# Attention products on 64x64 tiles of the TensorE array, with padded, joined loads two chunks ahead

**Trace summary.** How to read it: one execution, slowest core, us unless ns; L and a number is a source line. 1 busy time by engine, 2 the same in 40 slices (tenths; PEclk the granted TensorE clock), 3 DMA queues, 4 the chain that set the end, 5 groups by cost and what they waited for, 6 DMA issues and landing times.

```text
span 878.5 us, 16856 instructions
## 1 busy us (share of the span) xinstructions
PE 847.5 (96%) x5278; PEld 769.3 (88%) x5278; DVE 407.2 (46%) x827; ACT 247.2 (28%) x514; POOL 406.3 (46%) x315
## 2 busy tenths in 40 slices
PE   5999999899999999999999999999999999999996
PEld 4988888789999999999988999999999999999995
DVE  7888778635543543534335553333333333333221
ACT  3333323122122212221223432223222233232221
POOL 7777887317666644528002333423433422523433
PEclk9999999999999999999999999999999999999999
DMA  6878697453535425173111000100100100000100
GB/s 184 245 224 235 194 247 216 146 188 109 189 111 187 133 94 188 46 260 109 47 55 46 19 19 10 46 19 10 46 18 1 50 22 0 36 0 0 37 1 36
DMA packets 48991, 83.96 MB, mean 96 GB/s; under 512 B 6816, under 2 KB 27040, under 8 KB 48544
## 3 DMA queue, kind: packets, MB, share of 16 engines
q1 hardware_dynamic: 35808, 60.59, 22.7%
q10 hardware_dynamic: 10048, 13.04, 4.6%
q0 software_dynamic: 3072, 9.46, 2.9%
HBM read 65.92 MB, written 17.15 MB: 95 GB/s over the span
## 4 chain that ended last, share of the span: by engine, by line
PE 78%; issue 12%; POOL 5%; DVE 2%; DMA 1%; SPq 1%; ACT 0%; POOLq 0%; DVEq 0%; ACTq 0%
PE bank L1494 10%; PE bank L1496 10%; PE bank L1495 10%; PE bank L1606 6%; PE bank L1608 6%; PE bank L1607 5%; PE bank L1625 5%; PE bank L1627 5%; PE bank L1626 5%; PE bank L1519 3%; PE bank L1414 2%; PE bank L1439 2%; POOL glo L734 2%; PE bank L1425 2%; PE bank L1380 2%
## 5 line engine op out<-in xcount | busy, mean ns | idle before, releaser
L734 POOL TENSOR_TENSOR glo<-gf,ghi 128x512 fp32r<-128x512 f32 x96 | 124.1, 1292 | 301.4 <-ACT ghi L1323 301.3
L1104 DVE TENSOR_SCALAR he<-he 128x512 f32<-128x512 f32 x96 | 41.0, 427 | 238.7 <-ACT he L1341 238.6
L1341 ACT ACTIVATE he<-bank 128x512 f32<-128x512 f32 x96 | 57.3, 597 | 251.3 <-PE bank L1608 251.3
L1625 PE MATMUL bank<-wout_hi,ghi 128*128 128x384 f32 x376 | 126.5, 336 | 0.3 <-issue 0.3
L1627 PE MATMUL bank<-wout_hi,glo 128*128 128x384 f32 x376 | 126.6, 337 | 0.0
L1626 PE MATMUL bank<-wout_lo,ghi 128*128 128x384 f32 x376 | 126.4, 336 | 0.0
L1606 PE MATMUL bank<-x2hi,win_hi 128*128 128x512 f32 x288 | 116.0, 403 | 0.1
L1608 PE MATMUL bank<-x2hi,win_lo 128*128 128x512 f32 x288 | 113.1, 393 | 0.0
L1607 PE MATMUL bank<-x2lo,win_hi 128*128 128x512 f32 x288 | 111.9, 389 | 0.0
L1494 PE MATMUL bank<-w_sb,hThi 128*128 x248 | 86.7, 350 | 3.0 <-DVE hTlo L966 1.8
L1495 PE MATMUL bank<-w_sb,hThi 128*128 x248 | 84.0, 339 | 0.0
(11 more groups left out here) (228 smaller groups left out, 1504.8 us busy)
## 6 DMA issues: line engine op xcount, KB each, us to landing
w_raw_up<-w SPq DMA_DIRECT2D x12, 768.0 KB, 6.3
w_raw_down<-w SPq DMA_DIRECT2D x12, 768.0 KB, 6.8
w_raw<-w SPq DMA_DIRECT2D x24, 256.0 KB, 4.2
y_rows<-ye ACTq DMA_DIRECT2D x31, 192.5 KB, 2.5
xg<-x_sorted ACTq DMA_DIRECT2D x30, 193.0 KB, 2.7
k_in<-kT SPq DMA_DIRECT2D x48, 96.0 KB, 3.2
r_in<-rT SPq DMA_DIRECT2D x48, 96.0 KB, 3.4
kn_in<-kn SPq DMA_DIRECT2D x24, 192.0 KB
```

Of the source, the lines that this page charges most:

```text
L734: pool.tensor_tensor(glo[f % GS][:, :], gf[f % 2][:, :], ghi[f % GS][:, :].bitcast(F32), ALU.subtract).then_inc(s.g_lo, 1)
L1341: act.activation(he[f % 2][:, :], bank[1 + f % 2][:, :], ACT.Exp).then_inc(s.exp_done, 1)
L1625: pe.matmul(to, ghi[f % GS][:, rows], wout_hi[:, f, :], start=(f == 0), stop=False)
```

**Starting point.**

| what | value |
|---|---|
| time, median of 3 runs | 878.89 us (878.85 to 878.94) |
| profiled execution: its own time | 880.22 us |
| profiled execution: span | 878.5 us |
| granted TensorE clock, mean | 0.994 of full speed |
| TensorE busy | 847.5 us (96%) |
| VectorE busy | 407.2 us (46%) |
| ScalarE busy | 247.2 us (28%) |
| GpSimd busy | 406.3 us (46%) |
| DMA moved | 83.96 MB, mean 96 GB/s |

**Reference program.**

```python
for t in range(S):                      # S = 768, D = 48
    kt, vt, rt = k[:, :, t], v[:, :, t], r[:, :, t]
    cur = einsum('bhd,bhe->bhde', u * kt, vt)
    y[:, :, t] = einsum('bhd,bhde->bhe', rt, state + cur)
    state = w[..., None] * state + einsum('bhd,bhe->bhde', kt, vt)
x = y as rows (B*S, H*D)
x = moe(x)          # softmax gate, one of 8 experts per row, relu between two products
out = elu(x @ w_in) @ w_out
```

**Patch.** The state is kept as 48x48 blocks, two heads above each other, without the zero blocks, and `old` and `own_sum` use 48x48 weights in four tiles of the array, 64 rows by 64 columns, at different positions. `heads` cuts each head's keys in two halves of 64 columns, which doubles its products. The order of the heads in the output is turned (`HEADS`), and the weights behind are turned with it on the host. The ageing of the state moves from ScalarE and VectorE to TensorE (`old_sums`, a product with a diagonal tile that accumulates onto `new_sums`), and ScalarE copies the sum out of PSUM. The state is not computed behind a batch's last chunk, and k's rows aren't loaded for it.

r, k and vT of a chunk come as one load of 112 partitions, with zeros stored in DRAM between the two halves; k's and v's rows come as another. Both have three buffers and are issued two chunks ahead. The memsets of pads go. The order on TensorE and VectorE within a chunk changes, and the low parts of the last four weight pieces are made after the attention's scatters (`LATE`).

```diff
+LATE = 3 * NC + 2
+HEADS = [2 * (2 * (q % 2) + (j + q // 2) % 2) + q // 2 for q in range(G) for j in range(2)]
+LS = 3
+R = 64 + DH
...
+        rkv_in = [ins(f"rkv_in{i}", [R, 3, G, C], F32) for i in range(LS)]
+        knv_in = [at(f"knv_in{i}", [P, 2, D], F32) for i in range(LS)]
...
+            def load_columns(n):
+                if n >= LS:
+                    sp.wait_ge(s.scaled, 2 * (n - LS) + 2)
+                    sp.sem_inc(s.sp_turn, 1)
+                    sp.wait_ge(s.rk_done, n - LS + 1)
+                    sp.sem_inc(s.sp_turn, 1)
+                    sp.wait_ge(s.own_done, n - LS + 1)
+                sp.dma_start(rkv_in[n % LS][:, :, :, :], rkv[n]).then_inc(s.rkv_in[n % LS], 16)
+            def load_rows(n):
+                if n >= LS:
+                    if (n - LS) % NC < NC - 1:
+                        sp.wait_ge(s.kn_done, sums(n - LS) + 1)
+                        sp.sem_inc(s.sp_turn, 1)
+                    sp.wait_ge(s.y_psum, n - LS + 1)
+                first = 1 if n % NC == NC - 1 else 0
+                sp.dma_start(knv_in[n % LS][:, first:, :], knv[n, :, first:, :]).then_inc(s.knv_in[n % LS], 16)
...
             for n in range(NT):
-                if n < NT - 1:
-                    load_rk(n + 1, (n + 1) % 2, n == 0)
-                if n:
-                    load_v(n, n % 2, n < 2)
+                if n < NT - 2:
+                    load_columns(n + 2)
+                    load_rows(n + 2)
...
@@ VectorE, per chunk
-                        scale(n + 1, (NC // 2) * b + (c + 1) // 2, (c + 1) % 2, False)
-                    mask(n, c % 2, fresh and c < 2)
-                        next_state(b, c)
-                        logits(n - 1, (c - 1) % NC)
-                    own_term(n, (NC // 2) * b + c // 2, c % 2)
-                    x_columns(n, c % 2, fresh and c < 2)
+                    mask(n)
+                    own_term(n)
+                        scale(n + 1)
+                        logits(n - 1, c - 1)
+                    x_columns(n)
...
@@ ScalarE
-                for g in range(G):
-                    last = act.activation(aged[:, g, :, :], state[c % 2][:, g, :, 0:DH], ACT.Copy, scale=decay[:, g:g + 1])
+            def keep_state(n):
+                act.wait_ge(s.sums_done, sums(n) + 1)
+                for half in range(2):
+                    rows = slice(64 * half, 64 * half + DH)
+                    act.activation(state[(n + 1) % 2][rows, :, :], ps_m[half][rows, :, :], ACT.Copy).then_inc(s.state_done, 1)
...
@@ TensorE
+            def tiles():
+                for p in range(G // 2):
+                    for j in range(2):
+                        for half in (j, 1 - j):
+                            yield 2 * p + (half + j) % 2, half, p, slice(64 * half, 64 * half + DH), slice(64 * j, 64 * j + DH)
...
                 for g in range(G):
-                    for half in range(2):
-                        rows = slice(64 * half, 64 * half + DH)
-                        last = pe.matmul(ps_s[half][:, g, :], k_s[slot][rows, g, :], r_s[slot][rows, g, :], start=True, stop=True)
+                    for j in range(2):
+                        for half in range(2):
+                            rows, cols = slice(64 * half, 64 * half + DH), slice(64 * j, 64 * j + 64)
+                            last = pe.matmul(ps_s[half][cols, g, :], k_s[slot][rows, g, cols], r_s[slot][rows, g, :], start=True, stop=True)
...
-                for g in range(G):
-                    last = pe.matmul(ps_c[:, g, :], spread_u[:, g, :], rk[slot][:, g, :], start=True, stop=True)
+                for g, half, p, rows, cols in tiles():
+                    last = pe.matmul(ps_c[half][cols, p, :], spread_u[rows, g, :], rk[slot][rows, g, :], start=True, stop=True)
...
+            def new_sums(n):
+                        last = pe.matmul(ps_m[half][64 * half:64 * half + DH, g, :], kn_s[k % 2][:, cols], v_in[n % LS][:, cols],
+                                         start=(g == 0), stop=True, skip_group_check=True)
+            def old_sums(n):
+                        last = pe.matmul(ps_m[half][rows, g, :], ageing[rows, g, :], state[n % 2][rows, g, :],
+                                         start=False, stop=True, skip_group_check=True)
+            def old(n):
+                pe.wait_ge(s.state_done, 2 * sums(n))
+                pe.wait_ge(s.xT_done, n)
+                for g, half, p, rows, cols in tiles():
+                    last = pe.matmul(ps_y[half][cols, p, :], state[n % 2][rows, g, :], r_s[n % 2][rows, g, :],
+                                     start=(p == 0), stop=False, skip_group_check=True)
...
+            def chunk(n):
+                b, c = n // NC, n % NC
+                if 0 < c < NC - 1:
+                    old_sums(n)
+                heads(n)
+                if n == 0:
+                    tables()
+                if c:
+                    old(n)
+                own_sum(n)
+                if n:
+                    rows_logits(n - 1)
+                else:
+                    new_sums(n)
+                inside(n)
+                if n + 1 < NT and (n + 1) % NC < NC - 1:
+                    new_sums(n + 1)
```

More of the change, by code:

```diff
@@ L136, in build @@
         rows_gate = at("rows_gate", [P, G, 2 * DH + E], F32)
-        warm = at("warm", [P, 1], F32)
-        halves = at("halves", [P, P], F32)
-        spread_u = at("spread_u", [P, G, P], F32)
+        zero = at("zero", [P, 1], F32)
+        spread_u = at("spread_u", [P, G, DH], F32)
+        ident_d = at("ident_d", [P, DH], F32)
+        ageing = at("ageing", [P, G, DH], F32)
         maskf = at("maskf", [P, C], F32)
         ins, ins_end = arena(nc, keep_end())
[L142 to L150, removed]
-        assert ins_end() <= low_end()
-        k_s = two(at, "k_s", [P, G, C])
-        rk = two(at, "rk", [P, G, C])
-        kn_s = two(at, "kn_s", [P, H, 64])
+        xhi_first_at = ins_end()
+        rkv_in = [ins(f"rkv_in{i}", [R, 3, G, C], F32) for i in range(LS)]
+        r_in, k_in, vT_in = ([t[:, i, :, :] for t in rkv_in] for i in range(3))
+        k_s = two(ins, "k_s", [R, G, C])
+        assert ins_end() <= low_end()
+        knv_in = [at(f"knv_in{i}", [P, 2, D], F32) for i in range(LS)]
+        kn_in, v_in = ([t[:, i, :] for t in knv_in] for i in range(2))
+        r_s = two(at, "r_s", [R, G, C])
+        rk = two(at, "rk", [R, G, C])
+        kn_s = two(at, "kn_s", [P, D])
         am = two(at, "am", [P, G, 2, C])
[L156 to L159, removed]
+        own = two(at, "own", [R, G, C])
+        xT = two(at, "xT", [R, G, C])
+        state = two(at, "state", [P, G, DH])
         lgt = at("lgt", [P, NC, E], F32)
@@ L268, in build @@
         assert last_raw_end() == raws_end()
-        bank = [ctx.enter_context(nc.psum_tensor(f"bank{i}", [P, 512], F32)) for i in range(8)]
+        banks = [ctx.enter_context(nc.psum_tensor(f"bank{i}", [P, 2, 512], F32)) for i in range(4)]
+        bank = [banks[i // 2][:, i % 2, :] for i in range(8)]
         def view(b, n, lo=0):
@@ L386, in build @@
             out_step = sem("out_step")
[L388 to L391, removed]
+            rkv_in = [sem(f"rkv_in{i}") for i in range(LS)]
+            knv_in = [sem(f"knv_in{i}") for i in range(LS)]
+            vT_first = sem("vT_first")
             xg_in = [sem(f"xg_in{i}") for i in range(XG)]
@@ L413, in split_now, with lows_now, sums @@
             return {FIRST + 2: [n - 2, n - 1], NT - 1: [n - 1, n]}.get(n, [n - 1])
+        def lows_now(n):
+            return [m for m in split_now(n) if m < LATE]
+        def sums(n):
+            return (NC - 1) * (n // NC) + n % NC
         block = ctx.enter_context(nc.Block())
@@ L443, in load_v @@
[L443 to L466, removed]
+            load_rows(0)
+            sp.dma_start(rkv_in[0][:, 2, :, :], rkv[0, :, 2, :, :]).then_inc(s.vT_first, 16)
@@ L535, in _ @@
             pool.memset(wpow[:, 0, :, :], 1.0).then_inc(s.wpow_ok, 1)
[L536 to L537 removed]
+            pool.memset(zero[:, :], 0.0)
             pool.memset(u_in[:, :], 0.0)
@@ L626, in batch @@
                     if not (last and c == NC - 1):
-                        products(n + 1, (NC // 2) * b + (c + 1) // 2, (c + 1) % 2, fresh and c == 0)
-                    for m in split_now(n):
+                        products(n + 1)
+                    for m in lows_now(n):
                         first_experts(m)
@@ L696, in _ @@
                 scatter_x(B - 1, c, B)
+            for m in range(LATE, 4 * PIECES):
+                first_experts(m)
             def expert_split(e, u):
@@ L765, in link @@
                 dve.wait_ge(s.tables, step[0])
[L769 to L774, removed]
             dve.memset(am[0][:, :, :, :], 0.0).then_inc(s.blocks_ok, 1)
@@ L1374, in heads @@
+            def heads(n):
+                slot = n % 2
                 pe.wait_ge(s.scaled, 2 * n + 2)
-                if not fresh:
+                if n:
                     pe.wait_ge(s.masked, 2 * n)
```

(61 more changed lines are left out.)

296 lines of the change are left out of this document (133 added, 163 removed).

**Outcome.** The edit cost 2.7% of the run time.

| | before | after |
|---|---|---|
| median of all runs | 878.91 us | 903.63 us (900.99 to 908.54) |
| ratio | | 1.027, interval 1.024 to 1.030 |
| profiled execution: its own time, span | 880.22, 878.5 us | 901.78, 900.1 us |
| granted TensorE clock, mean | 0.994 | 0.963 |
| DMA moved | 83.96 MB | 85.65 MB |

The kernel became 24.7 us slower. The first product of the experts starts at 175.78 us where it started at 158.88, and some 5 us more are lost just behind it; from 200 us on the two kernels run alike.

The account below looks back on a forecast made before the run. TensorE was taken to set the attention's end, with DMA close behind: 5.2 us a chunk saves 12 us, earlier loads some 5, the shorter start 3 to 4, together about 20 us; 859 us, range 849 to 872.

Parts of the forecast that it names:

- the 20 us of gain that were forecast: Attention stage: 12 us from shorter chunks, some 5 from earlier loads, 3 to 4 from the start; together about 20 us.
- The products become shorter, a TensorE chunk of 5.0 us: TensorE in attention: four 64x64 tiles side by side take about 0.8 us off a 5.76 us chunk.
- The strongest way to the other side: Attention: four tiles run only two at a time, a chunk takes some 6.6 us, kernel 889 us; slower had chance 0.10.
- the 5.2 of the sum: Attention: time taken per chunk, 5.2 us, giving 22 x 0.56 = 12 us.
- Earlier loads give back some 5 of the 9 us of waits: Attention: loads issued earlier recover some 5 us of 4.60 us for v's rows and 4.7 us TensorE idle.
- the 4.60 us near the start: Attention, near the start: stretch counted as lost to loading v's rows, 4.60 us.
- ScalarE loses four scalings: Attention: the change relieves ScalarE of four scalings; no time of its own was given.
- The DMA engines leave 5.1 us a chunk: Attention's steady stretch: 4.8 us of DMA per chunk, about 7% more with padding, 5.1 us less what longer packets save.
- The start is 3 to 4 us shorter: Start of the kernel: fewer memsets and loads issued at once give back 3 to 4 us.

**Why the prediction was wrong.**

The prediction was 859 us, faster, in a range of 849 to 872; the time is 903.6 us, 2.7% slower. The main cause of the outcome is the order of the load queue. Each 256 KB piece of expert weights was issued behind the deep loads for two chunks ahead and so left one chunk later than before. ScalarE, which makes the high parts of these pieces, waited 67 us for them instead of 21, GpSimd waited 42 us instead of 16 for ScalarE, and what stood behind on either engine came late. With the pieces issued ahead of those loads the changed kernel took 885.4 us, 18 us less; with the pieces delayed by a chunk, and nothing else, the kernel before took 903.6 us, as much as the whole loss. The two do not have to agree: 6.5 us of the changed kernel's loss, and the 20 us of gain that were forecast, must come from the points below, as far as they were found.

- "The products become shorter, a TensorE chunk of 5.0 us": right, and more than forecast. A free chunk takes 4.69 us, for 5.76 before, although the token rows behind the small tiles take 1.07 us for 0.87, which the sum left out. Four 64x64 tiles do run side by side: two groups of 0.92 and 0.91 us take 0.44 each. The strongest way to the other side, that tiles run only two at a time, did not happen; the kernel is slower by a way that I had not named. But a chunk took 6.77 us on average and not the 5.2 of the sum, since most chunks do not run freely.
- "Earlier loads give back some 5 of the 9 us of waits": this step failed. I counted the loads that became earlier and did not ask what they pushed back in the same queue. The waits for v's rows went, and 46 us of new waits for weights came on ScalarE. The 9 us were too many as well: the 4.60 us near the start are the length of a transfer, and TensorE was busy for 4.59 us of it. All that TensorE waited for v's rows between 15 and 152 us in the kernel before is 4.5 us, in three waits:

```profile
PE bank L1401 <- DMA v_in<-vn: 4.5, 3, 2.0
```

- "ScalarE loses four scalings", taken as pure relief: this step failed too. ScalarE's copy of the state now stands between the state's sum and the own term, because both use PSUM banks 6 and 7. A late piece thus stops TensorE in the same chunk: 2.30 us at 31.77 us, until ScalarE's copy is out, and 10.0 us in all in front of the own term. This link is not the only way to lose the time: with the token rows put ahead of the own term nothing waited for the copy there, and the kernel took 906.2 us.
- Not in the sum at all: TensorE's clock. Between 50 and 147 us it was granted 0.75 to 0.77 on average, that is about half of the time at the lower of its two levels, 1.2 GHz, and a group of 1.07 us takes up to 1.98 us there. The gaps precede these stretches, and with the pieces early the clock is 0.92 to 0.95. Gaps are not the whole of it: the kernel before with late pieces had TensorE as idle (28.91 for 28.99 us busy of 34), at 0.95. With wide products for the scores, half as many, the clock came back only in part (0.77 to 0.85 in the three stretches). Which product or gap makes the difference stays open, and so does what the clock costs here: the kernel before lost the same time with late pieces at 0.92 to 1.00.
- "The DMA engines leave 5.1 us a chunk": not what limited. They were less busy than before (0.71 for 0.81 between 84 and 126 us). Later, with the other costs out, loading seven eighths less of the weights gained 2.3 us, and taking the padding away gained nothing.
- "The start is 3 to 4 us shorter": wrong. The own term of chunk 0 waited for u and the gate's weights, which landed at 13.5 us among the larger loads, and the scores of chunk 1 began at 19.7 us for 16.2. Issuing these constants first did not make the kernel faster (886.1 us against 876.1 without it), so what the start costs in the end is open.
- Two parts of the change that I read past. The low parts of the last four pieces, made behind the attention on GpSimd, held a VectorE instruction on 8 elements of each partition for 5.60 us and TensorE 4.8 us longer than before; their old order alone gave 2.4 us of the median, and 7.3 us with the pieces early. And the routing's small tables went from PSUM to SBUF: with that alone the kernel before took 886.8 us, 8 us more, as instructions of 0.2 us took 1.3 us beside GpSimd's. The Trainium skill says under SBUF — State Buffer, "SBUF: two separate sides", that VectorE instructions with two SBUF inputs contend with GpSimd instructions that read SBUF, and that the loser waits; the traces here agree: beside GpSimd's work 0.20 us with one input in PSUM and 1.23 to 2.94 us with both in SBUF.

With the pieces early, the low parts made where they were before and the tables in PSUM the change is level with the kernel before (876.1 us). The costs do not simply add: the single ones (18.2, 2.4 and 8 us) sum to more than 24.7 us, and a part of each hides behind the others. With wide products for the scores, the routing's steps moved and the pieces one chunk earlier still, the kernel takes 871.9 us, 0.992 of before (0.990 to 0.995). So the best form that was found is 7 us ahead, not 20, and a part of these may belong to the routing's new place, which was not tried on the kernel before.

**What to carry to other kernels.**

When loads are moved forward in a queue, list what shares the queue and when each of those transfers now leaves; price the engine that waits for them and everything that stands behind it. Follow such a piece until the path closes on the queue again: here piece, ScalarE, GpSimd, next loads, next piece. When work moves to another engine, ask what that engine waits for just before it, since what stands behind a wait comes late with it. Before a stretch of a transfer is booked as lost, look how long the engine that sets the end really waited for it. Keep the small operands of a busy VectorE in PSUM where GpSimd works at the same time.

**What the runs showed of the hardware.**

- Four tiles of 64x64 work at the same time with float32 operands: 16 records of 48x48 weights and 128 columns take 0.44 us, 27.5 ns each, where the full array takes 0.91 us for 8. A full-array group directly behind them takes 1.07 us, where it took 0.87 us behind another full-array group. Cutting the scores from two tiles of 64x128 into four, which cover the same array, brings only 0.05 us a chunk (5.71 for 5.76), and the fastest version was 5.7 us slower with them.
- A VectorE instruction with two SBUF inputs can be held for as long as GpSimd works: 5.60 us for 8 elements of each partition, up to the end of four GpSimd subtractions of together 4.91 us.
- The same idle time (28.9 to 29.0 us busy of 34, 34.7 of 42) left TensorE's clock at 0.95 to 1.00 in one kernel and 0.75 to 0.76 in another.
- TensorE had gaps of up to 2.69 us inside a group of independent products, with nothing waited for in the profile. They sum to 4 to 7 us in the kernels with the pieces early and four tiles, while the DMA engines were 0.88 to 0.97 busy between 50 and 84 us, to 1.3 us with these at 0.80, and to 0.5 us at most with half as many products for the scores. Each of the 39 over 0.2 us ended 1.2 to 1.8 us after a 16 KB packet had landed on the DMA queue of kind "instruction".
- The changed kernel's versions are less even: the kernel before stays within 6 us between the runs of a round, those with the pieces early spread over 5 to 18 us, with wide products for the scores too.
